# Third weight chunk staged in idle result buffers, weight cuts placed earlier, and the last tile's sums turned block by block

**Profiler page.** One profiled execution on the slowest core, in us unless ns is written; L12 is line 12 of the kernel. 1 busy time (PEld: TensorE's weight loads), 2 busy tenths in 40 slices (PEclk: granted clock), 3 DMA queues, 4 the chain that ended last, 5 costly groups with the idle time before them and its releaser, 6 DMA issues.

```text
span 1166.9 us, 26783 instructions
## 1 busy us (share of the span) xinstructions
PE 1151.5 (99%) x9788; PEld 925.2 (79%) x9788; DVE 898.1 (77%) x1302; ACT 765.2 (66%) x1324; POOL 781.9 (67%) x601
## 2 busy tenths in 40 slices
PE   7999999999999999999999999999999999999998
PEld 5777778888888888878888888888888878788886
DVE  6789787888878878788787878878788787876443
ACT  5875666666667666666666666666666666666665
POOL 7897676675756757566675766757567576666654
PEclk9999999999999999999999999999999999999999
DMA  7321111020100202011020110201001011000101
GB/s 201 103 68 38 12 32 48 15 65 0 52 26 13 65 0 65 13 31 47 0 78 0 31 47 13 65 0 51 27 13 51 13 31 47 27 14 0 29 1 41
DMA packets 61313, 43.03 MB, mean 37 GB/s; under 512 B 46948, under 2 KB 55266, under 8 KB 61280
## 3 DMA queue, kind: packets, MB, share of 16 engines
q1 hardware_dynamic: 61280, 42.60, 12.9%
HBM read 24.89 MB, written 6.29 MB: 27 GB/s over the span
## 4 chain that ended last, share of the span: by engine, by line
PE 94%; DVE 2%; POOL 2%; DMA 1%; ACT 1%; SPq 0%; issue 0%; DVEq 0%; POOLq 0%
PE h L413 43%; PE acc L465 29%; PE acc L446 19%; DMA x_tile<-in_x 1%; PE h L433 1%; DVE g_full L1048 1%; PE acc L475 1%; POOL g_lo L1265 1%; DVE tap L995 0%; PE acc L455 0%; DVE pre L1039 0%; POOL g_full L1306 0%; DVE acc L978 0%; POOL in_lo L1259 0%; ACT g_hi L735 0%
## 5 line engine op out<-in xcount | busy, mean ns | idle before, releaser
L1265 POOL TENSOR_TENSOR g_lo<-g_full,g_hi 128x512 fp32r<-128x512 f32 x511 | 715.4, 1402 | 371.8 <-ACT g_hi L735 369.3
L735 ACT ACTIVATE g_hi<-g_full 128x512 fp32r<-128x512 f32 x512 | 322.7, 630 | 112.4 <-PE acc L475 101.9
L1039 DVE TENSOR_SCALAR pre<-h 128x512 f32<-128x512 f32 x245 | 168.9, 689 | 132.8 <-PE h L433 131.8
L719 ACT ACTIVATE pre<-pre 128x512 f32<-128x512 f32 x245 | 155.0, 633 | 164.6 <-DVE pre L1039 161.6
L1052 DVE SCALAR_TENSOR_TENSOR g_full<-pre,h 128x512 f32<-128x512 f32 x256 | 174.9, 683 | 106.0 <-ACT pre L722 105.4
L722 ACT ACTIVATE pre<-h 128x512 f32<-128x512 f32 x256 | 152.5, 596 | 104.9 <-PE h L433 102.4
L413 PE MATMUL h<-feed_hi,in_lo 64*128 64x512 f32 x512 | 200.8, 392 | 2.9 <-DVE g_full L1048 2.9
L446 PE MATMUL acc<-g_lo,out_tail 64*128 64x512 f32 x508 | 201.1, 396 | 2.3 <-POOL g_lo L1265 2.3
L433 PE MATMUL h<-feed_tail,in_tail_hi 64*128 64x512 f32 x512 | 202.5, 396 | 0.0
L433 PE MATMUL h<-feed_hi,in_lo 64*128 64x512 f32 x512 | 200.6, 392 | 0.0
L413 PE MATMUL h<-feed_hi,in_hi 64*128 64x512 f32 x512 | 200.4, 391 | 0.0
(11 more groups left out here) (132 smaller groups left out, 3282.8 us busy)
## 6 DMA issues: line engine op xcount, KB each, us to landing
x_tile<-in_x SPq DMA_DIRECT2D x13, 960.0 KB, 4.8
result<-o_tile SPq DMA_DIRECT2D x16, 384.0 KB, 2.5
stage_out<-in_moe_w_out SPq DMA_DIRECT2D x8, 384.0 KB, 4.3
stage_in<-in_moe_w_in SPq DMA_DIRECT2D x8, 256.0 KB, 2.9
gen<-in_weight_gen SPq DMA_DIRECT2D x16, 112.0 KB, 2.5
stage_tail<-in_moe_w_in SPq DMA_DIRECT2D x16, 64.0 KB, 3.1
stage_tail<-in_moe_w_in SPq DMA_DIRECT2D x8, 128.0 KB, 4.0
x_tile<-in_x SPq DMA_DIRECT2D x2, 384.0 KB, 3.4
```

Source lines behind the costliest of these rows:

```text
L719: nc.scalar.activation(pre[:, slot, :], pre[:, slot, :], ACT.Exp).then_inc(pre_ready, 1)
L735: nc.scalar.activation(g_hi[:, f % RING, :], g_full[:, f % RING, :], ACT.Copy).then_inc(hi_ready, 1)
L1039: nc.vector.tensor_scalar(pre[:, f % RING, :], h_bank[f % RING][:, :], 0.0, None, ALU.min).then_inc(min_ready, 1)
L1265: nc.gpsimd.tensor_tensor(g_lo[:, slot, :], g_full[:, slot, :], g_hi[:, slot, :].bitcast(F32), ALU.subtract).then_inc(lo_ready, 1)
```

**Old kernel.**

| what | value |
|---|---|
| median of three runs | 1171.1 us (1170.37 to 1171.53) |
| time of the profiled execution | 1168.65 us |
| its span | 1166.9 us |
| granted TensorE clock, mean of the span | 0.999 |
| TensorE busy | 1151.5 us (99%) |
| VectorE, ScalarE, GpSimd busy | 898.1, 765.2, 781.9 us |
| TensorE busy between 28 and 32 us | 1.82 of 4.00 us |

**Computes.**

```python
def _attn_ref(x, weight_gen):            # softmax over 7 taps, then a causal weighted sum
    w = np.exp(weight_gen - weight_gen.max(-1, keepdims=True))
    w = w / (w.sum(-1, keepdims=True) + 1e-09)
    x_unf = x_pad[:, idx, :].reshape(B, S, K, H, group)
    return np.einsum('bshk,bskhg->bshg', w, x_unf).reshape(B, S, D)

def _moe_ref(x, w_in, w_out):            # ELU between two matrix products
    h = x @ w_in
    return np.where(h > 0, h, np.exp(np.minimum(h, 0)) - 1) @ w_out

def _moe2_ref(x, w_in, w_out):           # h * relu6(h + 3) / 6 between two products
    h = x @ w_in
    return (h * np.clip(h + 3, 0, 6) / 6) @ w_out

# batch 2, seq 4096, d_model 192, heads 8, taps 7, d_ff 2048; all float32
# result = _moe2_ref(_moe_ref(_attn_ref(x, weight_gen), ...), ...)
```

**Modification.** The third chunk (c = 2) gets a staging place of its own in `y_raw`, `z_main` and `o_tile`, and is loaded with no wait; chunks 3 and later alternate between slots 0 and 1 and wait for the cuts of the chunk that held the slot before. ScalarE cuts all of chunks 0 and 1 before it rounds the first tile's x, and two parts of chunk 2 before the first step; the later cuts stand at other, mostly earlier steps. The softmax of the second tile is spread over steps 0, 1 and 2. The last tile's `z_main` is copied in four pieces of 128 columns, each turned when it is there, and the turned blocks go to three banks (`h`, `acc_main[1]`, `acc_tail[1]`), from which VectorE and ScalarE copy them out.

```diff
+        last_turned_tail = h_all[:, 0, 0:cols // 2]
-        cut_step = dict(zip(range(8, 8 * chunks), (2, 3, 4, 5, 6, 7, 8, 9, 10, 11, 12, 13, 15, 16, 17, 18,
-                                                   20, 21, 22, 23, 26, 27, 40, 42)))
+        cut_step = dict(zip(range(8, 8 * chunks), (0, 1, 2, 3, 4, 6, 7, 8, 9, 10, 11, 13, 14, 15, 16, 17,
+                                                   18, 19, 20, 21, 22, 23, 40, 42)))
+        staged = [(stage_in[:, i, :], stage_tail[:, i, :], stage_out[:, i, :, :]) for i in range(2)]
+        staged.append((y_raw[:, :], z_main[:, :], o_tile[:, :, :]))
+        def stage_of(c):
+            if c < 3:
+                return c, 1, None
+            return (c + 1) % 2, (c - 3) // 2 + 2, c - 2 if c > 4 else c - 3
...
             def load_chunk(c):
-                layer, n, slot = c // chunks, c % chunks, c % 2
+                layer, n = c // chunks, c % chunks
+                slot, _, before = stage_of(c)
+                main_in, tail_in, rows_out = staged[slot]
-                if c >= 2:
-                    sp.wait_ge(stage_lo, 4 * (c - 1))
+                if before is not None:
+                    sp.wait_ge(stage_lo, 4 * (before + 1))
...
             pe.wait_ge(z_summed, 2 * tiles)
             for j in range(tile_rows, blocks):
-                turn_last(j)
-            pe.wait_ge(last_copied, 1)
-            for j in range(3):
-                main = turn_last(j)
-            main.then_inc(last_main, 1)
-            pe.wait_ge(last_copied, 2)
-            turn_last(3).then_inc(last_rest, 1)
+                turn = nc.tensor.transpose(last_turned_tail[:, (j - tile_rows) * P:(j - tile_rows + 1) * P], z_block(j),
+                                           identity[:, :])
+            turn.then_inc(last_tail_turned, 1)
+            for j in range(tile_rows):
+                pe.wait_ge(last_copied, j + 1)
+                bank = (acc_main, acc_tail)[j // 2][1]
+                turn = nc.tensor.transpose(bank[:, j % 2 * P:(j % 2 + 1) * P], z_block(j), identity[:, :])
+                if j % 2 == 1:
+                    turn.then_inc((last_main, last_rest)[j // 2], 1)
...
             soften(0)
             move_soft(0, soft_first)
-            for n in range(4):
+            for n in range(8):
                 cut_weight(n)
             for part in range(4):
                 round_x(0, 0, 1, part)
-            for n in range(4, 8):
+            for n in range(8, 10):
                 cut_weight(n)
             def during_first(f):
-                if f == 1:
+                if f == 0:
                     soften(1)
                 for n in cuts_at(f):
-                    cut_weight(n)
+                    if n >= 10:
+                        cut_weight(n)
...
-            for c in (slice(0, 3 * P), slice(3 * P, cols)):
+            for j in range(tile_rows):
+                c = slice(j * P, (j + 1) * P)
                 nc.scalar.activation(z_main[:, c], acc_main[0][:, c], ACT.Copy).then_inc(last_copied, 1)
-            act.wait_ge(last_main, 1)
+            act.wait_ge(last_rest, 1)
             act.wait_ge(o_stored, 16 * (tiles - 1))
-            nc.scalar.activation(o_tile[:, 0:3, 0:P], turned[1][:, 0:3 * P].rearrange("p (j d) -> p j d", d=P), ACT.Copy
+            nc.scalar.activation(o_tile[:, 2:4, 0:P], acc_tail[1][:, 0:2 * P].rearrange("p (j d) -> p j d", d=P), ACT.Copy
                                  ).then_inc(o_ready, 1)
...
             def ops_at(f):
-                return {0: (0, 1), 2: (2, 3, 4, 5), 3: (6, 7), 4: (8, 9), 5: (10,), 6: (11, 12), 7: (13,),
+                return {0: (0, 1), 1: (2, 3), 2: (4, 5), 3: (6, 7), 4: (8, 9), 5: (10,), 6: (11, 12), 7: (13,),
                         8: (14, 15), 9: (16, 17), 10: (18, 19)}.get(f, ())
...
-            dve.wait_ge(last_rest, 1)
+            dve.wait_ge(last_tail_turned, 1)
             dve.wait_ge(o_stored, 16 * (tiles - 1))
-            nc.vector.tensor_copy(o_tile[:, 3, 0:P], turned[1][:, 3 * P:4 * P]).then_inc(o_ready, 1)
-            dst, src = tail_out(1)
-            nc.vector.tensor_copy(dst, src).then_inc(o_ready, 1)
+            nc.vector.tensor_copy(o_tile[:, :, P:d_model].rearrange("p (u c) d -> p c u d", c=2),
+                                  last_turned_tail.rearrange("p (c u d) -> p c u d", c=2, u=2)).then_inc(o_ready, 1)
+            dve.wait_ge(last_main, 1)
+            nc.vector.tensor_copy(o_tile[:, 0:2, 0:P], acc_main[1][:, 0:2 * P].rearrange("p (j d) -> p j d", d=P)
+                                  ).then_inc(o_ready, 1)
```

More of the change, by code:

```diff
@@ L178, in build_program @@
         gen_loaded = sem("gen_loaded")
-        stage_loaded = [sem(f"stage_loaded{i}") for i in range(2)]
-        stage_out_loaded = [sem(f"stage_out_loaded{i}") for i in range(2)]
+        stage_loaded = [sem(f"stage_loaded{i}") for i in range(3)]
+        stage_out_loaded = [sem(f"stage_out_loaded{i}") for i in range(3)]
         stage_hi = sem("stage_hi")
@@ L216, in build_program @@
         last_copied = sem("last_copied")
+        last_tail_turned = sem("last_tail_turned")
         last_main = sem("last_main")
@@ L241, in weight_part @@
             c, part = n // 4, n % 4
-            layer, chunk, slot = c // chunks, c % chunks, c % 2
+            layer, chunk = c // chunks, c % chunks
+            main_in, tail_in, rows_out = staged[stage_of(c)[0]]
             hid = slice(chunk * chunk_cols, (chunk + 1) * chunk_cols)
             fs = slice(chunk * chunk_steps, (chunk + 1) * chunk_steps)
[L245 to L248, removed]
+            return [(main_in, in_hi[:, layer, hid], in_lo[:, layer, hid]),
+                    (tail_in, in_tail_hi[:, layer, hid], None),
+                    (rows_out[:, :, 0:P], out_hi[:, layer, fs, :], out_lo[:, layer, fs, :]),
+                    (rows_out[:, :, P:d_model], out_tail[:, layer, fs, 0:tail],
                      out_tail[:, layer, fs, tail:P])][part]
@@ L272, in tap_shares @@
             return rows_k, by_tap(shares)[:, :, k:k + 1].to_broadcast([P, groups, group])
-        def tail_out(side):
-            return (o_tile[:, :, P:d_model].rearrange("p (u c) d -> p c u d", c=2),
-                    turned_tail[side].rearrange("p (c u d) -> p c u d", c=2, u=2))
         def by_tap(ap):
@@ L305, in load_chunk @@
             def load_chunk(c):
-                layer, n, slot = c // chunks, c % chunks, c % 2
+                layer, n = c // chunks, c % chunks
+                slot, _, before = stage_of(c)
+                main_in, tail_in, rows_out = staged[slot]
                 hid = slice(n * chunk_cols, (n + 1) * chunk_cols)
-                if c >= 2:
-                    sp.wait_ge(stage_lo, 4 * (c - 1))
+                if before is not None:
+                    sp.wait_ge(stage_lo, 4 * (before + 1))
                 done = stage_loaded[slot]
-                sp.dma_start(stage_in[:, slot, :], w_in[layer][0:P, hid]).then_inc(done, 16)
+                sp.dma_start(main_in, w_in[layer][0:P, hid]).then_inc(done, 16)
                 tail_rows = w_in[layer][P:d_model, hid]
                 for u in range(2):
-                    sp.dma_start(by_step(stage_tail[0:tail, slot, :])[:, :, u, :], by_step(tail_rows)[:, :, 1 - u, :]
+                    sp.dma_start(by_step(tail_in[0:tail, :])[:, :, u, :], by_step(tail_rows)[:, :, 1 - u, :]
                                  ).then_inc(done, 16)
-                sp.dma_start(stage_tail[tail:P, slot, :], tail_rows).then_inc(done, 16)
-                sp.dma_start(stage_out[:, slot, :, :],
+                sp.dma_start(tail_in[tail:P, :], tail_rows).then_inc(done, 16)
+                sp.dma_start(rows_out,
                              w_out[layer][:, n * chunk_steps:(n + 1) * chunk_steps, :]
@@ L683, in _ @@
                 whole_main(f, 1, 0)
-            def turn_last(j):
-                return nc.tensor.transpose(acc[1][:, (j + 1) * P:(j + 2) * P], z_block(j), identity[:, :])
             pe.wait_ge(z_summed, 2 * tiles)
             for j in range(tile_rows, blocks):
-                turn_last(j)
-            pe.wait_ge(last_copied, 1)
-            for j in range(3):
-                main = turn_last(j)
-            main.then_inc(last_main, 1)
-            pe.wait_ge(last_copied, 2)
-            turn_last(3).then_inc(last_rest, 1)
+                turn = nc.tensor.transpose(last_turned_tail[:, (j - tile_rows) * P:(j - tile_rows + 1) * P], z_block(j),
[7 more added lines that the diff above has]
+                    turn.then_inc((last_main, last_rest)[j // 2], 1)
         @block.scalar
@@ L703, in cut_weight @@
                 c = n // 4
+                slot, times, _ = stage_of(c)
                 if n % 4 == 0:
-                    act.wait_ge(stage_loaded[c % 2], 64 * (c // 2 + 1))
+                    act.wait_ge(stage_loaded[slot], 64 * times)
                 if n % 4 == 2:
-                    act.wait_ge(stage_out_loaded[c % 2], 16 * (c // 2 + 1))
```

(1 more changed line is left out.)

**After the run.** New time over old: 0.9949, so faster.

| what | before | changed |
|---|---|---|
| median of five runs each | 1170.37 us (1168.27 to 1171.53) | 1163.81 us (1163.52 to 1164.56) |
| ratio of changed to before | | 0.9949 (95%: 0.9936 to 0.9962) |
| time of the profiled execution | 1168.65 us | 1163.52 us |
| its span | 1166.9 us | 1161.7 us |

The ratio is worth 6.0 us (4.4 to 7.5) on 1170.37 us; the medians lie 6.6 us apart. 1167.1 us was forecast, with a range from 1165.0; the changed kernel is faster than the range allows.

The account below looks back on a forecast made before the run. TensorE, busy 99% at full clock, was taken as the bound. Start waits of 2.3, 0.9 and about 0.6 us (3.8 us) plus 0.2 us of tail gave 4.0 us less: 1167.1 us, range 1165.0 to 1169.3.

Parts of the forecast that it names:

- The load of x as the longest wait: Start, second tile's x load behind the third chunk: issued near 13.5 us instead of 19.73, it removes a 2.3 us wait.
- The wait behind the second tile's convolution: Start of the kernel: TensorE's 0.9 us of idle time for the second tile's convolution was to go away.
- GpSimd's idle steps, 0.6 us: Start: GpSimd cuts two parts in formerly idle steps, taking about 0.6 of TensorE's 2.3 us wait for low parts.
- The tail, 0.2 us: Kernel's end: VectorE's two copies no longer come last, ScalarE's copy of two blocks does; estimated 0.2 us less.
- The strongest way to the other side: Before the first step: third chunk lands late or delays the second; over 4 us lost gives 1172 us; slower chance 0.04.
- The full clock: Whole kernel: TensorE was taken as busy 99% of the span at a full clock, with no gain counted for clock.

**Why the prediction was wrong.**

**The main cause.** TensorE, which bounds the kernel, gets its operands earlier in the first 88 us. Between the first tile's transposes and the g of step 29 the changed kernel needs 3.79 us less. The parts, added one by one and read from one trace each: the early x of the second tile gives 1.6 us (1.9 at step 12, 0.3 lost again; made late again in the changed kernel it costs 1.57), eight ScalarE cuts ahead of the first x 0.3 us, the second tile's softmax spread over three steps 1.0 us, and the earlier steps of the later cuts 0.9 us. Their sum is 3.8 us. The split between ScalarE's cuts and the softmax is the least sure: in the trace with the cuts alone the second weight chunk came late, and with 0.25 us put right for that it is nearer 0.6 and 0.8 us (an estimate from the g of step 0, which gained 0.05 us there and 0.30 us in the four kernels that got it in time). The new tail adds 0.26 us. That is 4.1 us of the 5.2 us between the two traces.

**The load of x as the longest wait.** The step said that the x load stood behind the third chunk, and that an early one removes a wait of 2.3 us. The mechanism held: x was issued at 13.24 in place of 19.73 us and VectorE no longer waited for it. The size was too large: with the third staging place alone TensorE's waits for g fell from 2.9 to 1.0 us, and 1.6 us of that was left at step 29. Swapping just the two loads, with no third staging place, gave the same 1.9 us at step 12, so the place was not what made it. The place serves the earlier cuts: ScalarE cut the third chunk from 16.65 us on, when the kernel before had not yet issued its load (16.71).

**The wait behind the second tile's convolution.** The step took away its 0.9 us. That was wrong: TensorE waits 0.9 us for `conv_tail` in the changed kernel as before. The convolution ends 3.2 us earlier, and TensorE comes to it 3.2 us earlier too. A wait between two chains that both move is not removed by moving both.

**GpSimd's idle steps, 0.6 us.** The step said that cuts put into idle steps of GpSimd take 0.6 us from TensorE's waits for low parts. These waits fell by only 0.2 us (2.3 to 2.1, the longest still 1.5). But the term stood for all that the new order gives, and as that it was the mis-sized one: ScalarE's order, the softmax and the steps of the cuts are worth 2.2 us together. The softmax was not in the sum at all. Four small operations of VectorE stood before the g of step 2, the last of them 1.35 us long, as GpSimd was at work, where with GpSimd idle it takes 0.39. In the changed kernel two of the four stand earlier; the last one, still 1.31 us long, now meets a cut. Rows of waits also do not hold all that can be won: those of TensorE fell by 2.5 us where the stretch fell by 3.8. Two matmuls on halves of the array run at the same time in this kernel, and a stretch in which one of the two is missing counts as busy. Between the first tile's transposes and the g of step 29 TensorE started 581 matmuls before and 579 after, nearly the same work, in 71.55 and 70.40 us of busy time, at a granted clock of 1.00 in both: 1.15 us of the gain is in no wait.

**The tail, 0.2 us.** It gained 0.26 us between the start of the copies and the issue of the store; with the old tail put back that gap was 1.89 us again, as before. This step held.

**The strongest way to the other side,** a third chunk in front of the second: ScalarE had cut the second chunk by 14.39 us, 0.3 us before the turned x came at 14.70. It did not happen there, but the margin was thin: in the trace with the third place and the eight cuts ahead of x, the second chunk came 0.8 us or more later than in the others with this order and held the rounding of x up by 0.29 us. The prediction's 1 us for every 1 us of delay leaves out this margin.

**The total.** The terms add up to 4.0 us as forecast and 4.1 us as measured in the traces, but by chance: one was too large, one void, one far too small. The forecast is 3.3 us above the measured 1163.81. What put the time outside the range lies elsewhere. 0.7 us is the starting point: the forecast was taken from 1171.1 us, the median of three runs, and that of five was 1170.37. 0.47 us is the first transposes, which began at 14.00 in place of 14.47 us. Before them stand matmuls on zeros that only keep TensorE busy. These two stretches of the kernel before show their pace (matmuls started in brackets, granted clock behind them):

```profile
7.00:9.00 2.00, 2.00 (x12) 1.00 0.92 257
9.00:11.00 2.00, 2.00 (x12) 1.00 1.00 249
```

and the same of the changed kernel:

```profile
7.00:9.00 2.00, 2.00 (x12) 1.00 1.07 272
9.00:11.00 2.00, 2.00 (x17) 1.00 1.09 259
```

The pace doubles, to 12 matmuls per us, before 11 us in one and only behind it in the other, while the granted clock reads 1.00 in all four. Over the eight traces the transposes began between 14.00 and 14.67 us with the same code of TensorE in front of them. The three kernels in which ScalarE cuts only four parts ahead of x lie at 14.47 to 14.67, the five with eight at 14.00 to 14.46; whether that is the change or chance is open. 0.67 us is the loop of 13 tiles, whose body is the same in all the kernels of this study and took from 920.08 us (the changed kernel, the lowest) to 921.73 us. And the profiled execution of the kernel before, 1168.65 us, lies near the low end of its runs, 1.7 us below their median, where the changed kernel's lies 0.3 us below. So the gain is 5.1 us by the profiled executions, 6.0 us by the ratio and 6.6 us by the medians.

**The full clock.** The prediction took TensorE's clock as full and put nothing for it. That holds for the profiled execution (mean granted clock 0.999) but not for all. Of the 33 runs of the kernel before that were timed beside the other kernels, 13 had a mean granted clock of 0.996 to 0.998; of the 48 runs of the changed kernel and the six kernels of the experiments none was below 0.999. The 13 had a median of 1171.1 us, the other 20 one of 1169.1 us. In one of the two groups of runs, though, the two kinds were alike (1171.1 and 1171.3 us; in the other 1171.5 and 1168.6 us). So the change, or any of its parts, also seems to keep the clock from falling in some executions, and that may be part of the 1.4 us by which the medians show more than the traces; how much is open, as no trace caught such a fall. A place where it could begin is the hole behind the late x: between 28 and 32 us TensorE was busy for 1.82 of 4.00 us in the kernel before and for 2.92 us or more in the seven others. That is not shown.

Whether the changed kernel itself scatters less (1.0 us in five runs, against 3.3 us) is open too: with the old tail or with a late x it scattered by 2.6 and 2.4 us in five runs. The range was built from the mechanisms alone and left no room for this scatter of the reference.

**What to carry to other kernels.**

Judge an early load by what is next in line behind it: measure the distance between two marks that both traces have, step by step, rather than add up rows of waits; waits between two chains that both move stay, and half-filled stretches of TensorE are in no wait. Where one engine works in order for two purposes (g for this tile, softmax for the next), look at each side operation that stands directly before a needed one, with its length in that place and not its usual one. Before a new buffer is made for a load, try the order of the loads: two swapped lines gave the same 1.9 us here.

**What the runs showed of the hardware.**

VectorE and GpSimd stretch each other here when both read two operands from SBUF. VectorE's softmax product took 0.39 us with GpSimd idle and 1.35 us at 23.88 with a g_lo of 1.29 us under way; GpSimd's `in_lo` took 2.08 us at 73.53 in place of 1.30 while VectorE multiplied `x_tile` by `soft` for 0.95 us at 73.49. The Trainium skill, "SBUF — State Buffer", section "SBUF: two separate sides", says that the two share a pair of ports as an exclusive lock, held for the whole instruction. The traces agree nearly: the g_lo had begun at 23.69 and had 1.10 us to go, and the product was lengthened by 0.96 us; the VectorE product had 0.91 us to go, and `in_lo` was lengthened by 0.78 us. The one that came first kept its usual length both times.

The x load took longer to land with a weight chunk close ahead of it. Issued straight behind the third chunk it took 7.86 us from issue to landing, straight behind the fourth 6.7 us. In the five kernels that issued it near 13.2 us, 1.4 us after the last part of the third chunk, it took 5.9 to 7.4 us, and ahead of the third chunk 4.7 us, as in the median of the later ones.
